# One-hot tiles laid out in pairs of columns, with a sixth of the marked ones on ScalarE, and a new order in the fourth batch and the short units

### What is the reference?

```python
def _moe_ref(x, w_gate, w1, w2):
    logits = x @ w_gate
    expert_idx = np.argmax(logits, axis=1)
    ...                                        # gate_w: softmax at the chosen expert
    for e in range(E):
        mask = expert_idx == e
        xe = x[mask]
        h = np.maximum(xe @ w1[e], 0.0)        # 128 -> 1024
        ye = h @ w2[e]                         # 1024 -> 128
        out[mask] = gate_w[mask, None] * ye
    return out

def reference(...):
    x = _attn_ref(...).reshape(B * S, D)       # the convolution
    x = _moe_ref(x, ...)
    return _moe2_ref(x, ...)                   # the same with an output gate
```

### Which lines change?

The one-hots' layout goes from `[128, number, 12 columns]` to `[128, 6 pairs, number, 2 columns]`, so a matmul's operand steps by 4 bytes and not by 24. VectorE makes five pairs of the marked row one-hots and ScalarE the sixth, with Square and Relu. In the fourth batch (of five), counting, scan and ranks move ahead of the last batch. In the second layer, the short units have the split of w1 in group 0 and the second products spread evenly over the groups.

```diff
-COLS = 12
+COLS, SIDE = 12, 2
...
-    number = np.tile(np.repeat(np.arange(Q), COLS), (P, 1))
+    number = np.tile(np.repeat(np.arange(Q), SIDE), (P, 1))
...
-    row_one = [sb(f"row_one{r}", [P, P, COLS], BF16, stack=late) for r in range(2)]
-    tile_one = [sb(f"tile_one{r}", [P, Q, COLS], BF16, stack=late) for r in range(2)]
-    row_mark = [sb(f"row_mark{r}", [P, P, COLS], BF16, stack=late) for r in range(2)]
+    row_one = [sb(f"row_one{r}", [P, GROUPS, P, SIDE], BF16, stack=late) for r in range(2)]
+    tile_one = [sb(f"tile_one{r}", [P, GROUPS, Q, SIDE], BF16, stack=late) for r in range(2)]
+    row_mark = [sb(f"row_mark{r}", [P, GROUPS, P, SIDE], BF16, stack=late) for r in range(2)]
...
+            count(LAST - 1)
             logits(G - 1)
             turn_logits(LAST)
-            count(LAST - 1)
             count(LAST)
             for m in range(STEPS):
                 pe.wait_ge(hot, m + 1)
+                pe.wait_ge(side_hot, m + 1)
                 for u in range(COLS):
-                    mm = pe.matmul(bank[:, 2, 0:Q], row_mark[m % 2][:, :, u], tile_one[m % 2][:, :, u],
+                    mm = pe.matmul(bank[:, 2, 0:Q], row_mark[m % 2][:, u // SIDE, :, u % SIDE],
+                                   tile_one[m % 2][:, u // SIDE, :, u % SIDE],
                                    start=m == 0 and u == 0, stop=m == STEPS - 1 and u == COLS - 1)
...
+            totals(LAST - 1)
             keep_logits(LAST)
-            totals(LAST - 1)
             exps(LAST)
             totals(LAST)
...
+            for m in range(STEPS):
+                wait(act, used, m - 1)
+                for u in range(SIDE):
+                    c = m * COLS + MINE * SIDE + u
+                    nc.scalar.activation(apart[m % 2][:, u, :], number[:, 0:P, 0], ACT.Square,
+                                         bias=scalars["less_row"][:, c:c + 1]).then_inc(squared, 1)
+                for u in range(SIDE):
+                    c = m * COLS + MINE * SIDE + u
+                    act.wait_ge(squared, m * SIDE + u + 1)
+                    ins = nc.scalar.activation(row_mark[m % 2][:, MINE, :, u], apart[m % 2][:, u, :], ACT.Relu,
+                                               bias=scalars["mark_f"][:, c:c + 1], scale=scalars["less_marks"][:, c:c + 1])
+                ins.then_inc(side_hot, 1)
...
             choose(LAST - 1)
             weigh(LAST - 1)
+            scan(LAST - 1)
+            ranks(LAST - 1)
             choose(LAST)
-            scan(LAST - 1)
             weigh(LAST)
             scan(LAST)
...
-            ranks(LAST - 1)
             ranks(LAST)
...
+            def numbers(k, groups):
+                return number[:, 0:k, :].unsqueeze(1).broadcast_to([P, groups, k, SIDE])
+
+            def of_columns(a, cols, k, groups):
+                return a[:, cols].rearrange("p (g u) -> p g u", u=SIDE).unsqueeze(2).broadcast_to([P, groups, k, SIDE])
...
-                V.tensor_tensor(row_one[m % 2][:, :, :], number[:, 0:P, :],
-                                row_b[:, cols].unsqueeze(1).broadcast_to([P, P, COLS]), ALU.is_equal).then_inc(chain, 1)
+                rows = slice(m * COLS, m * COLS + MINE * SIDE)
+                V.tensor_tensor(row_one[m % 2][:, 0:MINE], numbers(P, MINE), of_columns(row_b, rows, P, MINE),
+                                ALU.is_equal).then_inc(chain, 1)
                 done[0] += 1
-                V.tensor_tensor(tile_one[m % 2][:, :, :], number,
-                                tile_b[:, cols].unsqueeze(1).broadcast_to([P, Q, COLS]), ALU.is_equal)
+                V.tensor_tensor(tile_one[m % 2][:, :, :, :], numbers(Q, GROUPS), of_columns(tile_b, cols, Q, GROUPS),
+                                ALU.is_equal)
                 dve.wait_ge(chain, done[0])
-                V.tensor_tensor(row_mark[m % 2][:, :, :], row_one[m % 2][:, :, :],
-                                mark[:, cols].unsqueeze(1).broadcast_to([P, P, COLS]), ALU.mult).then_inc(hot, 1)
+                V.tensor_tensor(row_mark[m % 2][:, 0:MINE], row_one[m % 2][:, 0:MINE], of_columns(mark, rows, P, MINE),
+                                ALU.mult).then_inc(hot, 1)
...
+def behind(i, g):
+
+    per = groups_of(i - 1) // groups_of(i)
+    if i < QUADS and g < 2:
+        return range(0, 2 * g)
+    return range(g * per, (g + 1) * per)
...
-            if 1 <= i <= UNITS and g:
-                per = groups_of(i - 1) // groups_of(i)
-                for k in range(g * per if g > 1 else 0, (g + 1) * per):
-                    layer2(i - 1, k)
             if g == 0 and i + 1 < UNITS:
                 turn(i + 1)
+            if 1 <= i <= UNITS:
+                for k in behind(i, g):
+                    layer2(i - 1, k)
...
+            quad = i < QUADS
+            if g == 0 and not quad and i + 1 < UNITS:
+                stage_w1(i + 1)
             if i < UNITS:
                 keep_hidden(i, g)
             if g == 0 and i + 1 < UNITS:
                 keep_x(i + 1)
-                stage_w1(i + 1)
+                if quad:
+                    stage_w1(i + 1)
...
+            if g == 0 and not quad and i + 1 < UNITS:
+                split_w1(i + 1)
             if i < UNITS:
                 keep_hidden(i, g)
             if g == 1 and i + 1 < UNITS:
                 keep_x(i + 1)
-            if g == (2 if quad else 1) and i + 1 < UNITS:
+            if g == 2 and quad and i + 1 < UNITS:
                 split_w1(i + 1)
```

More of the change, by code:

```diff
@@ L639, in choose_experts @@
     w1_parts, w2_whole = weights
-    table = sb("itab_s", [P, (Q + 15) * COLS], BF16, stack=early)
-    number = table[:, 0:Q * COLS].rearrange("p (k u) -> p k u", u=COLS)
-    mark = table[:, Q * COLS:Q * COLS + QA]
+    table = sb("itab_s", [P, Q * SIDE + QA], BF16, stack=early)
+    number = table[:, 0:Q * SIDE].rearrange("p (k u) -> p k u", u=SIDE)
+    mark = table[:, Q * SIDE:Q * SIDE + QA]
+    GROUPS = COLS // SIDE
+    MINE = GROUPS - 1
+    apart = [sb(f"apart{r}", [P, SIDE, P], stack=early) for r in range(2)]
+    scalars = {k: sb(f"{k}_c", [P, QA], stack=early) for k in ("less_row", "mark_f", "less_marks")}
+    squared, side_hot, scalars_kept = sem("c_squared"), sem("c_side_hot"), sem("c_scalars")
     at = sb("at", [P, 3, 512], stack=early)
@@ L652, in choose_experts @@
     keep = {n: sb(f"keep{n}_c", [P, E * (n + 1)], stack=early) for n in sorted({n for _, n in BATCHES})}
-    f180 = {k: sb(f"{k}_c", [P, QA], stack=early) for k in ("rank", "tr", "packed", "x", "w", "w2", "v1", "v3")}
+    f180 = {k: sb(f"{k}_c", [P, QA], stack=early) for k in ("rank", "tr", "packed")}
     i180 = {k: sb(f"{k}_c", [P, QA], I32, stack=early) for k in ("rank_i", "tr_i", "row_i", "packed_i")}
@@ L657, in choose_experts @@
     e8i = {k: sb(f"{k}_c", [P, E], I32, stack=early) for k in ("cnt_i", "pairs_i", "quads_i")}
-    three_i = sb("three_i", [P, 3, QA], I32, stack=early)
-    three = sb("three", [P, 3, QA], stack=early)
     of_all = sb("of_all", [P, QA, E], stack=late)
-    row_one = [sb(f"row_one{r}", [P, P, COLS], BF16, stack=late) for r in range(2)]
-    tile_one = [sb(f"tile_one{r}", [P, Q, COLS], BF16, stack=late) for r in range(2)]
-    row_mark = [sb(f"row_mark{r}", [P, P, COLS], BF16, stack=late) for r in range(2)]
+    f180 |= {k: sb(f"{k}_c", [P, QA], stack=late) for k in ("x", "w", "w2", "v1", "v3")}
+    three_i = sb("three_i", [P, 3, QA], I32, stack=late)
+    three = sb("three", [P, 3, QA], stack=late)
+    row_one = [sb(f"row_one{r}", [P, GROUPS, P, SIDE], BF16, stack=late) for r in range(2)]
+    tile_one = [sb(f"tile_one{r}", [P, GROUPS, Q, SIDE], BF16, stack=late) for r in range(2)]
+    row_mark = [sb(f"row_mark{r}", [P, GROUPS, P, SIDE], BF16, stack=late) for r in range(2)]
     found = sb("found", [P, Q], stack=late)
@@ L834, in _ @@
                         totals(j)
+            totals(LAST - 1)
             keep_logits(LAST)
-            totals(LAST - 1)
             exps(LAST)
             totals(LAST)
+            act.wait_ge(scalars_kept, len(BATCHES) + 2)
+            act.wait_ge(tables_in, 16)
+            act.wait_ge(rows_out[1], 16)
+            act.wait_ge(rows_out[2], 32)
+            act.wait_ge(rows_out[3], 16)
+            for m in range(STEPS):
[10 more added lines that the diff above has]
+                ins.then_inc(side_hot, 1)
         @block.vector
@@ L899, in ranks @@
                 V.tensor_copy(f180["tr"][:, lo:lo + n], i180["tr_i"][:, lo:lo + n])
+                V.tensor_scalar(scalars["less_row"][:, lo:lo + n], i180["row_i"][:, lo:lo + n], -1.0, None,
+                                ALU.mult).then_inc(scalars_kept, 1)
                 link(V.tensor_copy(row_b[:, lo:lo + n], i180["row_i"][:, lo:lo + n]))
@@ L903, in _ @@
             dve.wait_ge(consts_in, 16 * const_dmas)
+            dve.wait_ge(tables_in, 16)
+            V.tensor_copy(scalars["mark_f"][:, :], mark).then_inc(scalars_kept, 1)
+            V.tensor_scalar(scalars["less_marks"][:, :], mark, -2.0, None, ALU.mult).then_inc(scalars_kept, 1)
```

### What does the profiler show before the change?

How to read it: one execution, slowest core, us unless ns; L and a number is a source line. 1 busy time by engine, 2 the same in 40 slices (tenths; PEclk the granted TensorE clock), 3 DMA queues, 4 the chain that set the end, 5 groups by cost and what they waited for, 6 DMA issues and landing times.

```text
span 2233.8 us, 37641 instructions
## 1 busy us (share of the span) xinstructions
PE 2083.4 (93%) x11012; PEld 1692.0 (76%) x11012; DVE 1646.6 (74%) x3538; ACT 967.9 (43%) x1655; POOL 1317.7 (59%) x1554
## 2 busy tenths in 40 slices
PE   7999999999999896799999999988399999999986
PEld 5888888888888642388888888877378888888886
DVE  4788888888888467577777777766567777777775
ACT  2111111111111160266766766766266666666664
POOL 1999999999999520346676666644313333333332
PEclk9999999999999995599999999999799999999999
DMA  3111111111111252111111111112701111111110
GB/s 105 44 50 50 52 50 50 50 50 50 50 50 53 101 196 93 27 28 42 44 41 43 42 41 42 37 31 31 207 21 42 46 46 45 46 46 45 34 37 18
DMA packets 96260, 121.36 MB, mean 54 GB/s; under 512 B 14942, under 2 KB 83554, under 8 KB 95362
## 3 DMA queue, kind: packets, MB, share of 16 engines
q1 hardware_dynamic: 75330, 82.22, 12.5%
q0 software_dynamic: 18624, 36.51, 5.6%
q10 hardware_dynamic: 2176, 1.07, 0.2%
HBM read 82.92 MB, written 38.71 MB: 54 GB/s over the span
## 4 chain that ended last, share of the span: by engine, by line
PE 52%; issue 2%; DVE 1%; SPq 1%; ACT 1%; DMA 1%; POOL 0%; ACTq 0%; DVEq 0%; POOLq 0%
PE bank L1524 8%; PE bank L1526 8%; PE bank L1525 8%; PE bank L1189 8%; PE bank L1191 7%; PE bank L1190 7%; PE bank L1227 2%; PE bank L1184 1%; PE bank L1519 1%; PE bank L1561 1%; SPq L1141 1%; DVE w2s L1348 0%; ACT ht L1279 0%; DMA w_next<-w2b 0%; PE bank L1237 0%
## 5 line engine op out<-in xcount | busy, mean ns | idle before, releaser
L1507 POOL DMA_INDIRECT out<-orow,xg_b x194 | 192.0, 990 | 429.9 <-DVE orow L1670 378.4
L1342 DVE SCALAR_TENSOR_TENSOR ht<-bank,ht 128x512 fp32r<-128x512 f32 x388 | 267.2, 689 | 172.0 <-ACT ht L1279 167.3
L1649 DVE SCALAR_TENSOR_TENSOR ht<-bank,ht 128x512 fp32r<-128x512 f32 x388 | 259.1, 685 | 159.3 <-ACT ht L1601 153.3
L1601 ACT ACTIVATE ht<-bank 128x512 fp32r<-128x512 f32 x388 | 229.8, 600 | 225.6 <-PE bank L1526 224.5
L1152 POOL DMA_INDIRECT xg_a<-token_rows,pick x194 | 222.5, 1147 | 167.7 <-issue 167.4
L1162 POOL DMA_INDIRECT regions<-srow,place_a x194 | 193.1, 995 | 203.6 <-DVE place_a L1433 158.5
L1279 ACT ACTIVATE ht<-bank 128x512 fp32r<-128x512 f32 x388 | 231.2, 597 | 185.4 <-PE bank L1191 182.0
L344 ACT ACTIVATE uparts<-us 128x540 fp32r<-128x540 f32 x64 | 41.9, 654 | 589.5 <-PE bank L373 492.2
L436 DVE TENSOR_TENSOR tmp<-bank,consts 90x512 f32<-90x512 f32 (+1 forms) x320 | 197.8, 618 | 50.4 <-POOL yb L520 37.5
L519 POOL TENSOR_TENSOR side<-tmp 90x256 f32<-90x256 f32 (+1 forms) x320 | 212.6, 664 | 18.2 <-DVE tmp L438 13.7
L520 POOL TENSOR_TENSOR side<-tmp 90x256 f32<-90x256 f32 (+1 forms) x320 | 213.4, 667 | 0.0
(11 more groups left out here) (235 smaller groups left out, 5429.2 us busy)
## 6 DMA issues: line engine op xcount, KB each, us to landing
us<-xc SPq DMA_DIRECT2D x64, 180.0 KB, 2.4
vs<-vc SPq DMA_DIRECT2D x64, 180.0 KB, 2.3
xe<-xc SPq DMA_DIRECT2D x64, 180.0 KB, 2.3
xg_b<-regions SPq DMA_DIRECT2D x41, 260.0 KB, 2.8
token_rows<-big SPq DMA_DIRECT2D x3, 2580.0 KB, 8.2
w_parts<-w1a SPq DMA_DIRECT2D x8, 512.0 KB, 7.4
w_whole<-w2a SPq DMA_DIRECT2D x8, 512.0 KB, 7.9
w_next<-w1b SPq DMA_DIRECT2D x8, 512.0 KB, 9.8
```

The source lines that it names most:

```text
L1342: V.scalar_tensor_tensor(ht[:, 1, cols], bank[:, g % 4, :], 0.0, ht[:, 0, cols].bitcast(F32), ALU.max, ALU.subtract).then_inc(hid_lo, 1)
L1601: nc.scalar.activation(ht[:, 0, 512 * g:512 * g + 512], bank[:, g % 4, :], ACT.Relu).then_inc(hid_hi, 1)
L1649: V.scalar_tensor_tensor(ht[:, 1, cols], bank[:, g % 4, :], 0.0, ht[:, 0, cols].bitcast(F32), ALU.max, ALU.subtract).then_inc(hid_lo, 1)
```

### What were the times without the change?

| | before |
|---|---|
| median of 3 runs | 2236.65 us (2235.94 to 2238.89) |
| the profiled execution, own time | 2235.61 us |
| its span | 2233.8 us |
| PE busy | 2083.4 us (93%) |
| DVE busy | 1646.6 us (74%) |
| ACT busy | 967.9 us (43%) |
| POOL busy | 1317.7 us (59%) |
| granted TensorE clock, 855 to 918 us | 0.50 |
| granted TensorE clock, 2115 to 2215 us | 1.00 |

### What was predicted before the run?

The prediction took TensorE to bound the inversion loop and the w1 split to delay the second layer's short units; savings of 21, 10 and about 1 us sum to 32, giving 2205 us, 8 times in 10 between 2196 and 2228.

### What happened to the run time?

Faster: a run takes 0.66% less time than it did.

The changed kernel takes 2221.99 us (2221.76 to 2223.78, 4 runs) against 2236.81 us for the kernel before (2235.94 to 2238.89, 4 runs): a ratio of 0.9934, 95% interval 0.9917 to 0.9951. It is 14.8 us faster, where 32 were forecast, and lies inside the range of 2196 to 2228 us.

A forecast was written before the change was run, and what follows sets the result against it.

The forecast's parts named there:

- VectorE at half its rate: Inversion loop: with pairs innermost VectorE processes one element where it did two; step 5.3 us, loop about 80, kernel 2240 us.
- a column step that does not matter: Inversion loop: the column step is not what slows TensorE; the loop stays at 4.2 us a step, kernel 2225 us.
- TensorE bound the loop, by the 24-byte step of its columns: Inversion loop: the 24-byte step doubles matmul time; at 4 bytes 0.18 us instead of 0.351, a TensorE step 2.2 us.
- VectorE would then set the pace, with 2.87 us a step, and 21 us would be saved: Inversion loop: VectorE becomes the limit at 2.87 us a step; loop from 66.3 us to 43.1 plus a last 2.2.
- ScalarE's four operations fit beside it: Inversion loop: ScalarE's four small operations fit beside VectorE's step of 2.87 us.
- Short units of the second layer, 10 us: Second layer's 15 short units: an earlier split of w1 recovers 0.7 us in some 14 units, 10 us.
- Ranking the fourth batch sooner, 1 us: Fourth batch: ranking it sooner fills a wait of VectorE, about 1 us saved.

### Why was the prediction right in direction and wrong in size?

The change saved 14.8 us (2236.81 to 2221.99 us), not 32, mainly because it put a wait for a transfer at the head of the stage that chooses the experts. That wait cost 13.6 us of the 23.4 us that the inversion loop gained. The loop gained as it did because TensorE reads its moving operand (the columns that it streams past the loaded weights) at a 4-byte step and no longer at 24 bytes: with the new layout alone the kernel took 2217.44 us. With the wait moved behind the third batch, the kernel took 2210.07 us, ratio 0.9882 (0.9866 to 0.9899) to the kernel before, and its span was 12.1 us below that of the changed one. Against the forecast the wait took 13.6 us, the short units fell 5.1 us short and the earlier ranking 1, while the loop gave 2.4 more: together 17.3 us, against the 17.2 us that were missing. The time did lie inside the forecast range of 2196 to 2228 us, but by luck: neither of the causes that the prediction named for a slower kernel, VectorE at half its rate or a column step that does not matter, came about, and the one that did was not among them.

- **TensorE bound the loop, by the 24-byte step of its columns: right.** The forecast was 0.18 us a matmul in place of 0.351 us. The contiguous matmuls that it compared with give 0.82 ns a column (0.42 us for 512, float32 and not bfloat16), so 0.16 us for 196 columns; the forecast wrote 0.18 without saying why, and that was the size that came. With the layout in pairs alone, 12 matmuls took 2.14 us, 0.178 us each, at an unchanged granted clock of 0.50, and the kernel 2217.44 us, ratio 0.9916. With only the moving operand in pairs they took 2.18 us; the moving operand alone at 24 bytes was not tried. What the Trainium skill says in "SBUF — State Buffer" (Door 1), that accesses in one 16-byte line run at full bandwidth, agrees with this for the moving operand; it would also lead one to expect a price for the weights' 24-byte step, and the measured price was 0.04 us in 12 loads.
- **VectorE would then set the pace, with 2.87 us a step, and 21 us would be saved: right, a little low.** The step is 2.77 us and the loop, to the copy of its result, went from 66.5 to 43.0 us: 23.4 us saved. The 3.13 us of own work that the forecast took from the step before, by leaving out its 1.07 us of idle time, were 0.1 too many: with the same 1536 elements and no waiting the step took 3.03 us. The fear that VectorE would lose half its rate with pairs innermost was unfounded: 1536 elements took 960 ns in pairs and 958 ns in twelves.
- **ScalarE's four operations fit beside it: right.** They take 0.69 + 0.90 us of the 2.77. They are worth 4.8 us: the loop took 47.8 us without them. Some 0.7 us of this is the last step's matmuls, which the changed kernel ran at a higher granted clock.
- **What the sum left out: the wait for the table, +13.6 us. This is the step that failed.** The prediction counted the operations on the marks as nothing and did not ask where they stand. ScalarE's operations need the marks as float32, so the change also adds to VectorE's part, in lines that the excerpt of the diff leaves out, two conversions of 0.25 us each behind `dve.wait_ge(tables_in, 16)`, a wait for the table that holds the marks. These three lines stand ahead of the copy of the gate weights, without which TensorE begins no transpose. Before, the same table was awaited only at the loop, 84 us later, and its place behind eight loads of 512 KB cost nothing. After, VectorE sat idle 13.31 us for it. The row needed was the start of VectorE's gate weight copy, 0.34 us after the first load, against a table issued 4.6 us after that load. The table is issued at 770.23 us and VectorE starts on it at 779.88, when the 4.2 MB ahead of it have gone through, although it has shrunk from 633 to 143 KB. The Trainium skill's "DMA: Bandwidth & Descriptors" (Queues, rings and completion order) says that on each DMA engine the descriptors of one issuing engine's ring are consumed in ring order. The trace agrees: the table landed 9.5 us after its issue.
- **Short units of the second layer, 10 us: mis-sized, 4.9 us.** The old wait for the split of w1 (0.88 us a unit, 11.5 us in all) did vanish. A new one for the split of w2 (mostly 0.37 us a unit, 7.0 us in all) took part of its place, since the second products start a group earlier while that split stayed where it was, and the first short units lost 1.2 us. The forecast of 0.7 us in each of 14 units kept 0.18 us back because VectorE and ScalarE would be nearly full; it left the new wait out. With these edits alone the kernel took 2231.55 us, ratio 0.9977 (0.9967 to 0.9986).
- **Ranking the fourth batch sooner, 1 us: nothing measurable.** From the gate weights' copy to the loop VectorE and TensorE took 84.33 us before, 84.22 after and 84.35 with the wait moved. The last batch's choice starts 3.0 us later after that copy (69.2 against 66.2 us), behind the ranks that now precede it, and this offsets what is saved behind it (15.0 against 18.2 us). This is read from traces; the reordering was not run by itself.

The terms as measured: -23.4 + 13.6 - 4.9 - 0.1 = -14.8 us, against -14.8. The agreement is closer than the terms are known: the stage's earlier start (-1.0) and the load of the second layer's weights (+2.1), which no part of the change explains, are left out.

### What carries over to other kernels?

Before pricing a small operation, find out what it waits for and who waits behind it on the same engine: half a microsecond of conversion put ahead of VectorE's copy of the gate weights cost 13.6 us, since its input was the ninth transfer of a queue. Where a matmul's time does not fit its columns at the granted clock, look at the byte step between the moving operand's columns: here 1.79 ns a column at a 24-byte step against 0.91 at 4 bytes, at the same clock. When a wait is removed by doing one thing earlier, list what else is now needed earlier: here the wait for the second weights' split took back 0.37 of 0.88 us a unit.

### What did the runs show of the hardware that was not expected?

- The weights pay next to nothing for a 24-byte step of bfloat16 columns: 12 pairs of weight load and matmul take 4.21 us with both operands at 24 bytes, 2.18 us with the weights alone at 24, and 2.14 us with neither, all at a granted clock of 0.50. The moving operand alone at 24 bytes was not run.
- TensorE's clock stayed at 0.50 (1.2 GHz) through the whole loop before, though TensorE was busy in 28.00 of 28.00 us from 890 to 918 us. In the changed kernel, where it idled 0.63 us of each 2.77 us step before the clock rose, the granted clock was 1.00 from 878 to 883 us, 0.50 from 886 to 889 and 1.00 again from 892 to 897; 12 matmuls took 1.23 us at the higher level and 2.14 us at the lower. It rose in the kernel with the marks converted later too (0.77 on the mean from 865 to 880 us). With the pairs all on VectorE, where TensorE idled 0.89 us of each 3.03, it stayed at 0.50. It was worth nothing from step to step, as VectorE set the pace: its step was 2.77 us at either level. Only the last step ended sooner by it, by some 0.7 us. What decided it the runs don't tell.
- ScalarE's operations on 128 x 128 elements with a bias per partition took 393 ns (Square) and 515 ns (Relu with a scale, writing every second bfloat16), 66% and 86% of the 600 ns of its 128 x 512 evictions.
